# Recurrent stage of a layered mixture kernel: order of first loads and first work, query powers in PSUM, place of the dense weight loads and splits

### What does this kernel compute?

```python
def _attn_ref(r, k, v, w, u):                 # B, H, S, D = 4, 8, 768, 48
    state = np.zeros((B, H, D, D), dtype=np.float32)
    for t in range(S):
        kt, vt, rt = (k[:, :, t], v[:, :, t], r[:, :, t])
        cur = np.einsum('bhd,bhe->bhde', u[None] * kt, vt)
        y[:, :, t] = np.einsum('bhd,bhde->bhe', rt, state + cur)
        state = w[None, :, :, None] * state + np.einsum('bhd,bhe->bhde', kt, vt)
    return y
def _moe_ref(x, domain_probs, w1, w2):        # 3072 x 384, 4 experts, F = 1024
    p = domain_probs / (domain_probs.sum(-1, keepdims=True) + 1e-09)
    for e in range(E):
        out += p[:, e:e + 1] * (np.maximum(x @ w1[e], 0.0) @ w2[e])
    return out
def _moe2_ref(x, w_gate, w1, w2):             # 8 experts, each takes N // 8 tokens
    order = np.argsort(-(x @ w_gate).flatten())
    # greedy: a token goes to its best expert with room
    for e in range(E):
        mask = assigned == e
        out[mask] = np.maximum(x[mask] @ w1[e], 0.0) @ w2[e]
    return out
# result: _moe2_ref(x=_moe_ref(x=_attn_ref(...) as rows, ...), ...)
```

### What does the change do?

`pow_r` moves from SBUF to PSUM bank 7, and `junk`, which shared its SBUF place, gets a place of its own. Of the constants, `cf` gets a semaphore of its own; the first loads come in another order; the eight first weight tiles are issued by SyncE in the last batch's first three chunks and not at the start. Of the first dense weights ScalarE makes `w_hi` of tiles 0 to 3, and GpSimd only their `w_lo`. The preparations ahead of the loop stand in another order on VectorE and GpSimd, `st` is zeroed by the memset alone, and TensorE's single wait ahead of the dense products becomes waits at its first three tiles.

```diff
@@ -124,8 +124,7 @@
         idx = new("idx", [P, E2, QB], i32)
         zero_t = new("zero_t", [P, 1])
         tick = new("tick", [P, 1])
-        pow_r_at = cursor[0]
-        pow_r = new("pow_r", [P, PAIRS, CH])
+        junk = new("junk", [P, 2, DM], bf16)
         tock = new("tock", [P, 1])
         gate_cols = new("gate_cols", [P, FT, 32])
         pick = new("pick", [P, E2])
@@ -160,7 +159,6 @@
         assert cursor[0] <= h_at + 2 * 4 * SLOTS * TB

         gate_two = at("gate_two", [P, 2, DM], fp32, at_least_at)
-        junk = at("junk", [P, 2, DM], bf16, pow_r_at)
         wg_b = w_raw[:, :, 0:DM]
         logit_t = [at(f"logit_t{i}", [P, TB], fp32, xs_at + 4 * ((i * KC + 2) * N + 2 * TB)) for i in range(LATE)]

@@ -182,6 +180,7 @@
         onehot = at("onehot", [P, KC, per_row, P], bf16, xs_at)

         ps = ctx.enter_context(nc.psum_tensor("ps", [P, 8, 512], fp32))
+        pow_r = ps[:, 7, :].rearrange("p (a t) -> p a t", a=PAIRS)

         def beside(bank, at_col, *shape):
             n = 1
@@ -202,11 +201,13 @@

         c_w = sem("c_w")
         c_u = sem("c_u")
+        c_f = sem("c_f")
         c_in = sem("c_in")
         a_rk = [sem(f"a_rk{i}") for i in range(SLOTS)]
         a_in = [sem(f"a_in{i}") for i in range(NC)]
         v_ch = sem("v_ch")
         a_set = sem("a_set")
+        a_pk = sem("a_pk")
         t_set = sem("t_set")
         a_kt = sem("a_kt")

@@ -289,14 +290,14 @@
                 eng.dma_start(to[:, slot, :, :], chunk).then_inc(landed[slot], 16)

             eng.dma_start(sq[:, 0, :], w_t).then_inc(c_w, 16)
-            eng.dma_start(cf[:], const_f).then_inc(c_in, 16)
-            load(rk, rk_t, 0, 0, a_rk)
             load(rkv, rkv_tok, 0, 0, a_in)
             eng.dma_start(u_b[:], u_rows).then_inc(c_u, 16)
+            load(rk, rk_t, 0, 0, a_rk)
+            eng.dma_start(cf[:], const_f).then_inc(c_f, 16)
+            for g in range(1, SLOTS):
+                load(rkv, rkv_tok, g, g, a_in)
+                load(rk, rk_t, g, g, a_rk)
             eng.dma_start(cb[:], const_b).then_inc(c_in, 16)
-            for g in range(1, SLOTS):
-                load(rk, rk_t, g, g, a_rk)
-                load(rkv, rkv_tok, g, g, a_in)
             eng.dma_start(wg[:], w_gate).then_inc(c_in, 16)
             eng.dma_start(p_raw[:], probs).then_inc(c_in, 16)

@@ -308,6 +309,9 @@
                         load(rk, rk_t, g + SLOTS, c % SLOTS, a_rk)
                         eng.wait_ge(a_yp, g + 1)
                         load(rkv, rkv_tok, g + SLOTS, (c + SLOTS) % NC, a_in)
+                        if last:
+                            for f in range(FT)[3 * c:3 * c + 3]:
+                                eng.dma_start(w_raw[:, f, :], experts[f]).then_inc(w_in[f], 16)

             with eng.Fori(0, B - 1) as n:
                 refill(n)
@@ -353,8 +357,6 @@

         @block.scalar
         def _(eng):
-            for f in range(FT):
-                eng.dma_start(w_raw[:, f, :], experts[f]).then_inc(w_in[f], 16)
             def diagonals(n, c):

                 b, g = c % SLOTS, n * NC + c
@@ -381,8 +383,12 @@
                 to = slice(n * S + c * CH, n * S + (c + 1) * CH) if isinstance(n, int) else bass.ds(n * S + c * CH, CH)
                 eng.activation(xs_hi[:, :, to], ps[:, 4 + c % 2, 0:DM].rearrange("p (k t) -> p k t", k=KC), ACT.Copy).then_inc(a_hi, 1)

-            eng.wait_ge(c_in, 16 * 4)
-            eng.wait_ge(a_set, 2)
+            def first_high(f):
+                eng.wait_ge(w_in[f], 16)
+                eng.activation(w_hi[:, f, :], w_raw[:, f, :], ACT.Copy).then_inc(w_h, 1)
+
+            eng.wait_ge(c_f, 16)
+            eng.wait_ge(a_set, 1)
             for c in range(2):
                 middles(0, c)
                 diagonals(0, c)
@@ -392,11 +398,16 @@
                     if not (last and c + 2 >= NC):
                         middles(n, c + 2)
                         diagonals(n, c + 2)
+                    if last and c + 2 == NC:
+                        first_high(0)
                     high_parts(n, c)

             with eng.Fori(0, B - 1) as n:
                 sequence(n)
             sequence(B - 1, last=True)
+            eng.wait_ge(a_sm, TILES + 1)
+            for f in range(1, 4):
+                first_high(f)

             with eng.Fori(0, (E1 * NTB - LATE - 1) * FT + 1, FT) as k0:
                 for f in range(FT):
@@ -468,14 +479,12 @@
             def split(f, e):

                 eng.wait_ge(w_in[f], e * 16 + 16)
-                eng.tensor_tensor(w_hi[:, f, :], w_raw[:, f, :], zero_t[:].to_broadcast([P, 2 * DM]), ALU.add).then_inc(w_h, 1)
+                if not isinstance(e, int) or f >= 4:
+                    eng.tensor_tensor(w_hi[:, f, :], w_raw[:, f, :], zero_t[:].to_broadcast([P, 2 * DM]), ALU.add).then_inc(w_h, 1)
                 eng.wait_ge(w_h, e * FT + (f + 1))
                 eng.tensor_tensor(w_lo[:, f, :], w_raw[:, f, :], w_hi[:, f, :].bitcast(fp32), ALU.subtract).then_inc(w_ok, 1)

-            eng.wait_ge(a_set, 2)
-            eng.wait_ge(a_kt, 1)
-            eng.wait_ge(c_in, 16 * 4)
-
+            eng.wait_ge(a_set, 1)

             def prep_own(n, c):
                 slot, b, g = c % NC, c % 2, n * NC + c
@@ -495,11 +504,11 @@

             eng.wait_ge(c_u, 16)
             prep_own(0, 0)
-            eng.tensor_tensor(st[:], w_end[:], w_end[:], ALU.subtract).then_inc(a_st, 1)
+            prep_own(0, 1)
+            eng.wait_ge(a_kt, 1)
             prep_kp(0, 0)
-            prep_own(0, 1)
+            prep_own(0, 2)
             prep_kp(0, 1)
-            prep_own(0, 2)

             def sequence(n, last=False):
                 for c in range(NC):
@@ -510,6 +519,7 @@
                         prep_kp(n, c + 2)
                     if not (last and c == NC - 1):

+                        eng.wait_ge(a_set, 3)
                         eng.wait_ge(a_sm, g + 2)
                         eng.wait_ge(a_yp, g + (1 + SLOTS))
                         if c + 1 < NC:
@@ -599,16 +609,17 @@
                 eng.wait_ge(v_ch, done[0])


+            eng.memset(zeros_f[:], 0.0)
             eng.memset(w_end[:], 0.0)
             eng.memset(v_mid[:], 0.0)
             eng.memset(kp[:], 0.0)
-            eng.memset(st[:], 0.0)
-            eng.memset(zeros_f[:], 0.0)
+            eng.memset(st[:], 0.0).then_inc(a_st, 1)
             eng.memset(ones_f[:], 1.0)
             eng.memset(zero_t[:], 0.0)
             eng.memset(cum[:], 0.0)
             eng.sem_inc(m_lo, SLOTS)
             step(eng.memset(left[:], float(sum(range(E2)))))
+            eng.sem_inc(a_set, 1)

             for s, n in ((a_at, 2), (a_tk, 1), (a_dg, SLOTS), (a_cd, 2), (a_lo, 2), (a_sm, 1), (b_lo, SLOTS), (b_y, TPB)):
                 eng.sem_inc(s, n)
@@ -617,21 +628,16 @@
             step(eng.reciprocal(sq[:, 1, :], sq[:, 0, :]))
             for _ in range(6):
                 step(eng.tensor_tensor(sq[:, 1, :], sq[:, 1, :], sq[:, 1, :], ALU.mult))
-            step(eng.tensor_copy(pow_r[:, :, 0:1], sq[:, 1, :].unsqueeze(2)))
+            eng.tensor_copy(pow_r[:, :, 0:1], sq[:, 1, :].unsqueeze(2))
             for a in range(PAIRS):
                 scan = eng.tensor_tensor_scan(pow_r[:, a, 1:CH], sq[:, 0, a:a + 1].to_broadcast([P, CH - 1]), zeros_f[:, 0:CH - 1],
-                                              pow_r[:, a, 0:1], ALU.mult, ALU.add)
+                                              sq[:, 1, a:a + 1], ALU.mult, ALU.add)
             step(scan)

             step(eng.tensor_tensor(pow_k[:], pow_r[:], sq[:, 0, :].unsqueeze(2).to_broadcast([P, PAIRS, CH]), ALU.mult))
             step(eng.tensor_copy(sq[:, 3, :], pow_k[:, :, CH - 1]))
             step(eng.reciprocal(pow_k[:], pow_k[:]))
-            step(eng.reciprocal(sq[:, 2, :], sq[:, 1, :]))
-            step(eng.tensor_tensor(sq[:, 3, :], sq[:, 3, :], sq[:, 2, :], ALU.mult))
-            for lo, i in HEADS:
-                eng.tensor_copy(w_end[lo:lo + D, :, i * D:(i + 1) * D], sq[lo:lo + D, 3, :].unsqueeze(2).to_broadcast([D, PAIRS, D])).then_inc(a_set, 1)
-            eng.wait_ge(t_set, 1)
-            eng.tensor_copy(pow_kt[:], ps[:, 6, :].rearrange("p (a b d) -> p a b d", a=PAIRS, b=2)).then_inc(a_kt, 1)
+            eng.sem_inc(a_pk, 1)
             p_flat = p_n[:].rearrange("p e j -> p (e j)")


@@ -674,12 +680,20 @@
                 eng.tensor_tensor(xs_lo[:, :, to], ps[:, 4 + c % 2, 0:DM].rearrange("p (k t) -> p k t", k=KC),
                                   xs_hi[:, :, to].bitcast(fp32), ALU.subtract).then_inc(a_lo, 1)

-            for c in range(2):
-                prep_ks(0, c)
-                prep_rs(0, c)
-            for c in range(3):
-                sum_own(0, c)
+            prep_ks(0, 0)
+            prep_rs(0, 0)
+            eng.wait_ge(t_set, 1)
+            eng.tensor_copy(pow_kt[:], ps[:, 6, :].rearrange("p (a b d) -> p a b d", a=PAIRS, b=2)).then_inc(a_kt, 1)
+            sum_own(0, 0)
+            prep_ks(0, 1)
+            prep_rs(0, 1)
```

(26 more changed lines are left out.)

### What did one profiled run look like?

How to read it: one execution, slowest core, us unless ns; L and a number is a source line. 1 busy time by engine, 2 the same in 40 slices (tenths; PEclk the granted TensorE clock), 3 DMA queues, 4 the chain that set the end, 5 groups by cost and what they waited for, 6 DMA issues and landing times.

```text
span 1280.9 us, 22634 instructions
## 1 busy us (share of the span) xinstructions
PE 1194.6 (93%) x8534; PEld 1072.4 (84%) x8534; DVE 619.3 (48%) x1579; ACT 302.4 (24%) x659; POOL 405.7 (32%) x316
## 2 busy tenths in 40 slices
PE   2778899999999999999999999999998789999996
PEld 1667699999999999999999999998786678888996
DVE  5999722222222222223444367877564566665511
ACT  1666211111111111111111111111202133333451
POOL 2999820000700000530000350000005346565883
PEclk9999999999999999999999999999996889999998
DMA  7566110000200000110000010000013333343530
GB/s 287 195 230 241 51 49 0 0 1 0 74 25 0 0 0 0 49 61 0 12 12 12 12 38 25 25 25 25 1 63 106 117 111 102 116 129 100 163 104 28
DMA packets 29709, 82.92 MB, mean 65 GB/s; under 512 B 3936, under 2 KB 8416, under 8 KB 29664
## 3 DMA queue, kind: packets, MB, share of 16 engines
q1 hardware_dynamic: 25440, 69.75, 16.2%
q0 software_dynamic: 3072, 9.44, 2.2%
q10 hardware_dynamic: 1152, 3.15, 0.6%
HBM read 72.88 MB, written 9.44 MB: 64 GB/s over the span
## 4 chain that ended last, share of the span: by engine, by line
PE 80%; DVE 9%; issue 5%; POOL 4%; DMA 2%; SPq 0%; DVEq 0%; ACT 0%; ACTq 0%; POOLq 0%
PE ps L1148 26%; PE ps L1150 24%; PE ps L1149 24%; DVE rs L650 2%; PE ps L1265 2%; POOL w_lo L549 1%; DMA p_raw<-probs 1%; DVE own L656 1%; DVE att L666 1%; DVE xs L674 1%; POOL xg L555 1%; PE ps L1279 1%; PE ps L1212 1%; POOL out L544 0%; PE ps L1313 0%
## 5 line engine op out<-in xcount | busy, mean ns | idle before, releaser
L728 DVE SCALAR_TENSOR_TENSOR h_lo<-ps,h_hi 128x512 fp32r<-128x512 f32 x176 | 121.7, 692 | 406.7 <-ACT h_hi L405 406.4
L1148 PE MATMUL ps<-w_hi,h_hi 128*128 128x384 f32 x904 | 309.2, 342 | 0.0
L1148 PE MATMUL ps<-xs,w_hi 128*128 (+2 forms) x768 | 297.0, 387 | 11.5 <-POOL w_lo L549 6.4
L1150 PE MATMUL ps<-w_hi,h_lo 128*128 128x384 f32 x904 | 304.2, 337 | 0.0
L1149 PE MATMUL ps<-w_lo,h_hi 128*128 128x384 f32 x904 | 303.5, 336 | 0.0
L1150 PE MATMUL ps<-xs,w_lo 128*128 (+2 forms) x768 | 294.0, 383 | 0.0
L1149 PE MATMUL ps<-xs,w_hi 128*128 (+2 forms) x768 | 293.6, 382 | 0.0
L405 ACT ACTIVATE h_hi<-ps 128x512 fp32r<-128x512 f32 x176 | 105.5, 600 | 629.0 <-PE ps L1150 629.0
L471 POOL TENSOR_TENSOR w_hi<-w_raw,zero_t 128x768 fp32r<-128x768 f32 x32 | 46.9, 1466 | 504.9 <-PE ps L1150 504.9
L549 POOL TENSOR_TENSOR w_lo<-w_raw,w_hi 128x768 fp32r<-128x768 f32 x64 | 115.9, 1833 | 257.7 <-ACT w_hi L425 257.4
L1148 PEld LDWEIGHTS ps<-w_hi,h_hi 128*128 128x128 f32 x904 | 169.9, 188 | 6.4
(11 more groups left out here) (176 smaller groups left out, 1152.0 us busy)
## 6 DMA issues: line engine op xcount, KB each, us to landing
w_raw<-experts SPq DMA_DIRECT2D x88, 384.0 KB, 3.1
rkv<-rkv_tok SPq DMA_DIRECT2D x24, 576.0 KB, 4.5
rk<-rk_t SPq DMA_DIRECT2D x24, 512.0 KB, 3.4
w_raw<-experts ACTq DMA_DIRECT2D x8, 384.0 KB, 8.9
x_rows<-x_tok SPq DMA_DIRECT2D x4, 768.0 KB, 3.5
gate_two<-w_gate_rows SPq DMA_DIRECT2D x4, 384.0 KB, 3.2
w_raw<-w_gate_rows SPq DMA_DIRECT2D x8, 192.0 KB, 2.3
x_rows<-x_tok SPq DMA_DIRECT2D x8, 192.0 KB, 1.9
```

Source lines behind the costliest of these rows:

```text
L728: eng.scalar_tensor_tensor(out=h_lo[:, f % SLOTS, :], in0=ps[:, 4 + f % SLOTS, :], scalar=0.0, in1=h_hi[:, f % SLOTS, :].bitcast(fp32), op ...
L1148: eng.matmul(out, a_hi, b_hi_, start=first, stop=False)
L1150: return eng.matmul(out, a_lo, b_hi_, start=False, stop=last)
```

### How long did it take before?

| | before |
|---|---|
| time, median of 3 runs | 1286.14 us (1282.23 to 1286.17) |
| profiled execution: time, span | 1282.72 us, 1280.9 us |
| mean granted TensorE clock | 0.982 of full |
| busy in the span: PE, VectorE, ScalarE, GpSimd | 93%, 48%, 24%, 32% |
| first `ks` of the loop starts / last `rs` starts | 35.26 us / 135.76 us |
| busy in those 100.50 us: PE, VectorE, ScalarE, GpSimd | 82.15, 100.50, 67.63, 96.28 us |
| last matmul of the stage starts, first dense one starts | 143.77 us, 146.62 us |
| last of the four small loads (`probs`): issued, landed after | 6.14 us, 14.83 us |

### Did it help?

The edit saved 1.8% of the run time.

| | before | after |
|---|---|---|
| time, median of 4 runs each | 1286.16 us (1282.23 to 1287.89) | 1262.76 us (1260.50 to 1266.11) |
| ratio, 95% interval | | 0.9824 (0.9804 to 0.9844) |
| profiled execution: time, span, mean granted clock | 1282.72, 1280.9 us, 0.982 | 1264.91, 1263.1 us, 0.977 |
| first `ks` of the loop starts | 35.26 us | 22.29 us |
| last recurrent matmuls (with `st`) start | 143.77 us | 122.98 us |

A forecast was written before the change was run, and what follows sets the result against it. Waits for small loads bounded the start, VectorE the loop, and w_lo then h_lo the hand-off. Savings of 15.0 + 8.9 + 2.6 = 26.5 off 1286.1 us gave 1259.5 us, range 1251 to 1266.

The forecast's parts named there:

- a sum of 26.5 us saved: Over the first 155 us: start 15.0, loop 8.9 and hand-off 2.6 us, taken off 1286.1 us.
- The start: Ahead of the loop: no engine waits until 20.97 us for small loads; loop starts near 20.2 us, saving about 15.0.
- The work on `w_end`: Ahead of the loop: last of the operations laid end to end from 12.1 us, about 1.1 us.
- My 8.1 us: From the powers at 12.1 us, named operations laid end to end, to the loop's start near 20.2 us.
- The loop: Recurrent chunks: 4.77 us each becomes 4.35, 0.42 times 21 chunks, saving 8.9 us; bounds 7 and 15.
- 0.7 us for the query product: In the loop on VectorE: with the powers in PSUM the product falls from 1498 ns to some 0.7 us.
- a chunk of 4.35 us: In the loop: chosen with VectorE at 4.0 us, GpSimd at 4.0 to 4.45, TensorE at 3.94 without waits.
- the 4.77 us of a chunk: In the loop before the change: VectorE, busy all the time, was said to set this length.
- The hand-off: Before the dense products: TensorE's 2.01 us wait for w_lo shrinks, h_lo still holds the second product; about 2.6 us saved.
- The risk that I named: TensorE's granted clock: the shifted start might lower it further, adding 38 us and giving 1298 us.
- My 19 us: TensorE's clock: cost of two slices of 32 us granted 0.6 and 0.8, about 19 us.
- the 38 us of the worst case: TensorE's clock: the shifted start doubles the 19 us cost twice over, adding 38 us, for 1298 us.

### Why was the prediction right, and where its terms were off?

**The outcome.** The kernel went from 1286.16 to 1262.76 us, a ratio of 0.9824. The forecast was 1259.5 us, between 1251 and 1266, with a sum of 26.5 us saved; 22.9 us are found in the traces ahead of the first product with `h_hi`. Two causes make most of it. The first is that the engines no longer stand until 21 us for small loads behind eight weight tiles: with the tiles and the shared wait both put back, the recurrent loop starts at 30.61 and not at 22.29 us and the kernel takes 1269.80 us, 7.0 us more. The second is that the query product reads its powers from PSUM: with only that undone, the kernel takes 1274.87 us, 12.1 us more.

**The start, 15.0 us forecast, 12.97 measured.** The mechanism was right, the size was 2.0 us too high. I laid the operations end to end from 12.10 us, the powers' time before the change. But the change sets GpSimd to work from 5.88 us beside VectorE's chain. The four scans then took 2.86 us, where they took 1.60 before the change and 1.60 in the kernels whose GpSimd was idle meanwhile; the powers came at 13.39 us, 1.3 us late. From the powers to the loop it took 8.90 us where I had taken 8.1. The work on `w_end`, for which I had 1.1 us, took 2.30 beside GpSimd's products (18.12 to 20.42 us; its copies alone 1.30 against 0.54), and the second key product 1.25 and not 0.69; for the rest I had taken about 1.0 us too much. My 8.1 us was itself loose: the operations that I named add up to some 7.5 us at their lengths alone, an estimate from the traces. The missed step is that work moved into idle time of GpSimd isn't free for VectorE.

**What at the start did it.** The tiles ahead of the small loads, put back alone, moved the loop's start by 0.70 us, the wait for all four loads alone by 0.84 us, both by 8.3 us. The single shifts are within what the start varies by: with GpSimd splitting all weight tiles and the start left as it is, the loop began 0.70 us later as well. The last small load lands at 13.6 us without the tiles. Waiting for it holds TensorE for some 1.6 us after the powers, but GpSimd, idle until then, no longer delays the scans, and the powers come 1.3 us sooner; with the tiles the load lands at 21 us, and nothing pays for that. The other 4.65 us are the order of the first loads and of the first work and the query powers in PSUM taken together. With the powers back in SBUF alone the loop began 2.49 us later, 0.80 of them from squarings that do not use the powers; the orders were not tried apart.

**The loop, 8.9 us forecast, 7.8 measured.** I took 0.7 us for the query product and a chunk of 4.35 us, between VectorE's 4.0 and GpSimd's 4.45. The product took 0.674 us, the chunk 4.43: GpSimd's end of that range. I had VectorE set the 4.77 us of a chunk before the change, but GpSimd was as full: its four products took 1.47, 1.34, 1.00 and 1.00 us, 4.81 in all. What shortened the chunk by 0.34 us is that its product with `u`, beside the query product, fell from 1337 to 1008 ns. VectorE's wait did not vanish but moved to the key product, the one product left with both operands in SBUF: 772 ns became 1229, and it makes GpSimd's next product 1.47 us where it takes 1.00 alone. With the query powers back in SBUF the product with `u` took 1337 ns again and the chunk 4.82 us. With the product with `u` left out of the changed kernel the chunk fell to 3.99 us and the kernel to 1252.96 us. The Trainium skill, page "SBUF — State Buffer", section "SBUF: two separate sides", calls the port pair that VectorE and GpSimd share "an **exclusive lock**, not a bandwidth split", taken by a VectorE operation with two SBUF inputs against a GpSimd one that reads SBUF. The trace agrees: the query product took 1498 ns with both operands in SBUF and 674 ns with one in PSUM, in both cases beside GpSimd's preparation of `ruk`. The weights issued in the last batch also stand ahead of a refill, for which GpSimd waits 1.40 us at 111 us; with the weights at the start that wait is gone, one of 1.72 us for a first load of tokens stands at 23.7 us in its place, and the loop takes 100.32 and not 100.69 us.

**The hand-off, 2.6 us forecast, 2.1 measured.** I had VectorE's preparations and then `h_lo` set the second product, the one with `h_hi`, and so it is: TensorE waits 0.66 us for `h_lo`. The term was too high since I kept the preparations' length. From the start of the last `xs_lo` to the first `h_lo` VectorE took 6.73 us before (145.20 to 151.93) and 7.16 after (124.41 to 131.57); `p_n`, with two operands in SBUF, now runs beside three `w_lo` products of GpSimd in a row and took 1.53 us, not 1.14. A small conversion with one SBUF operand, `prio_s`, stood beside them too and took 1.48 us, not 1.09; two shorter steps gained 0.35 us. With GpSimd splitting all tiles again the distance from the last recurrent matmuls to the first product with `h_hi` was 11.52 us; in the changed kernel and in all the others that keep the split it was 9.40 to 9.42. The split by two engines is the cause of the 2.1 us.

**The risk that I named**, a lower granted clock of TensorE, is real in kind but not in size. At a mean granted clock of 0.982 the changed kernel's spans were 1258.6 and 1258.7 us, at 0.977 and 0.976 they were 1263.1 and 1264.3. The kernel before, too, has times from 1282.23 to 1287.89 us. My 19 us for what the clock costs rested on two low slices; the line has three, at 0.6, 0.8 and 0.8, which by the same working is an estimate of 26 us, and the doubling that gave the 38 us of the worst case had no row behind it.

### What carries over to other kernels?

When VectorE and GpSimd are both full, look for VectorE operations whose both operands are in SBUF and put one operand that stays fixed into PSUM if a bank is free; then look again, since the wait moves to the next such operation. In this kernel a shared semaphore and a bulk load ahead of it cost 8.3 us together and less than 1 us each: once each consumer waited for what it reads, the place of the bulk load hardly mattered. Landmarks in the trace (first and last operation of a stage) settle terms of 1 to 2 us that times spread over 5 us can't; but look how far they move where nothing was changed. Here the start moved by 0.7 us, the hand-off by 0.02.

### What did the runs show of the hardware that I had not expected?

The same four scans took 1.60 us with GpSimd idle, whether they wrote SBUF or PSUM, and 2.34 and 2.86 us with GpSimd's products beside them. A scan reads two operands, and here both were in SBUF; the reciprocal, with one, took 3.35 us in every kernel, also in the changed one, where a product of GpSimd (10.06 to 11.05 us) lies inside it. The number of SBUF operands is not the whole of it: the two copies into `w_end`, with one operand, took 0.54 us with GpSimd idle, 1.30 us in the changed kernel and 2.10 us in the two kernels with the shared wait put back. How much depends on how the two engines happen to stand: six squarings of 128x4 elements took 1.14 us, or 1.94 or 2.51 us when GpSimd's first products began 0.06 or 0.58 us sooner.

The mean granted clock of one and the same kernel came out between 0.976 and 0.982 from run to run, worth 4.5 to 5.7 us of span, a fifth to a quarter of the whole gain. The low stretches lie between 940 and 1060 us in the two profiles. The mean was 0.68 and 0.84 of full from 960 to 992 and from 992 to 1024 us before the change, and 0.64 and 0.83 from 950 to 1010 and from 1010 to 1030 us after it, a mix of the two levels of 1.2 and 2.4 GHz.
